# Attention and two expert layers on one core: rank products in the middle of the next slot, half-tile scores on all partitions, and the first table ahead of the branch's join

## The diff under test

The rank products of a tile move from the end of a slot to the middle of the next one (between the two products of a full tile, between the two transposes of a half tile), and `y_rows` moves from ahead of `y_of` to behind the dot products. The squares of a tile's `y_sb` are taken one slot later on ScalarE, behind the copy of the next rows. A half tile's `y_sb` is made on all 128 partitions, the lower and the upper copy the same; its dot products are four instead of eight, against a second table `emb_two` that holds four experts on the lower 64 partitions and four on the upper. This table is loaded on ScalarE's queue behind the third tile's rows. Scores, norm and row number go to a small buffer `y_pay`, which GpSimd copies to `y_row`. The first table of layer 0 is built inside both branches, ahead of their join.

```diff
+        emb_two = x_tok[:, :, :].rearrange("p j c -> p (j c)")[:, 0:E // 2 * DM]
+        s_emb_two = sem("s_emb_two")
...
                     nc.gpsimd.tensor_copy(y_row[:, 0:DM], y_sb).then_inc(L.yc, 1)
+                    pool.wait_ge(L.row, i + (1 + FIRST))
+                    hold_pool()
+                    nc.gpsimd.tensor_copy(y_row[:, DM:DM + E + 2], y_pay[:, :]).then_inc(L.yp, 1)
                     pool.wait_ge(L.yc, i + (1 + FIRST))
+                    pool.wait_ge(L.yp, i + (1 + FIRST))
                     pool.wait_ge(L.pos, i + (2 + FIRST))
...
+            def load_emb_halves():
+
+                act.wait_ge(x_binned, 1)
+                for at, es in ((0, slice(0, E // 2)), (UNIT, slice(E // 2, E))):
+                    act.dma_start(emb_two[at:at + UNIT, :],
+                                  expert_emb[es, :].rearrange("e d -> (e d)").partition_broadcast(UNIT))\
+                        .then_inc(s_emb_two, 16)
...
-                def high_sums(i):
-
+                def other_sums(i):
+
+                    act.wait_ge(L.sc, i + (1 + FIRST))
                     act.wait_ge(L.mm2, i + (1 + FIRST))
                     act.wait_ge(L.y, i + FIRST)
-                    nc.scalar.activation(tmp_b[0:UNIT, :], banks[4][UNIT:P, :], ACT.Copy).then_inc(L.yt, 1)
-
-                def squares(i):
-                    act.wait_ge(L.y, i + (1 + FIRST))
-                    act.wait_ge(L.row, i + FIRST)
+                    if n == 0:
+                        nc.scalar.activation(tmp_b[UNIT:P, :], banks[4][0:UNIT, :], ACT.Copy, scale=scale[0:UNIT, :])
+                    nc.scalar.activation(tmp_b[0:UNIT, :], banks[4][UNIT:P, :], ACT.Copy,
+                                         scale=scale[UNIT:P, :]).then_inc(L.yt, 1)
+
+                def squares_before(L, i):
+                    act.wait_ge(L.y, i + FIRST)
+                    act.wait_ge(L.row, i + (FIRST - 1))
                     nc.scalar.activation(y_sq, y_sb, ACT.Square, accum_out=y_norm[:, :]).then_inc(L.sq, 1)
...
+                if n == 0:
+                    squares_before(L, 1)
                 next_copy(2)
                 act.sem_inc(L.yt, 1)
+                fills(range(1, E // 2))
                 if n == 0:
-                    squares(1)
-                fills(range(1, E // 2))
+                    load_emb_halves()
...
                         next_copy(i + 1)
+                        if n == 0:
+                            squares_before(L, i)
                         act.sem_inc(L.yt, 1)
-                        if n == 0:
-                            squares(i)
                     with act.Fori(mid, end) as i:
                         relu_half(i)
                         gate_exps(i, e)
                         next_copy(i + 1)
-                        high_sums(i)
                         if n == 0:
-                            squares(i)
+                            squares_before(L, i)
+                        other_sums(i)
...
+                    if half:
+                        issue(V.reciprocal(scale[UNIT:P, :], g_tmp4[0:UNIT, 2:3]))
+                        V.reciprocal(scale[0:UNIT, :], g_tmp4[0:UNIT, 2:3]).then_inc(L.sc, 1)
+                    else:
+                        V.reciprocal(scale[:, :], g_tmp4[:, 2:3]).then_inc(L.sc, 1)
...
-                    chain(V.tensor_tensor(y_sb[0:UNIT, :], banks[4][0:UNIT, :], tmp_b[0:UNIT, :], ALU.add))
-                    V.tensor_scalar(y_sb[0:UNIT, :], y_sb[0:UNIT, :], scale[0:UNIT, :], None, ALU.mult).then_inc(L.y, 1)
+                    rows = P if n == 0 else UNIT
+                    V.scalar_tensor_tensor(out=y_sb[0:rows, :], in0=banks[4][0:rows, :], scalar=scale[0:rows, :],
+                                           in1=tmp_b[0:rows, :], op0=ALU.mult, op1=ALU.add).then_inc(L.y, 1)
...
-                def next_scores(i):
+                def next_scores(i, half):
 
                     dve.wait_ge(L.y, i + (1 + FIRST))
                     V.memset(pad_v[:, 0:1], 0.0)
                     ids = pay[:, bass.ds(i + 1, 1), 2 * E:2 * E + 1].rearrange("p o c -> p (o c)")
                     issue(V.tensor_scalar(r1[:, 4:5], ids, 0.0, None, ALU.is_gt))
-                    issue(V.tensor_tensor(pre1[:, :], pre1[:, :], hot1[:, :], ALU.add))
-                    for e in range(E):
-                        t_ = V.tensor_tensor_reduce(dot_out[e], y_sb, emb[:, e * DM:(e + 1) * DM], 1.0, 0.0,
+                    if half:
+                        dve.wait_ge(s_emb_two, 32)
+                    table, scored_here = (emb_two, E // 2) if half else (emb, E)
+                    for e in range(scored_here):
+                        t_ = V.tensor_tensor_reduce(dot_out[e], y_sb, table[:, e * DM:(e + 1) * DM], 1.0, 0.0,
                                                     ALU.mult, ALU.add, dot[:, e:e + 1])
                     chain(t_)
-                    dve.wait_ge(L.yc, i + (1 + FIRST))
-                    neg = y_row[:, DM:DM + E]
-                    chain(V.tensor_tensor(neg, dot[:, :], emb_inv, ALU.mult))
+                    y_rows(i)
+                    issue(V.tensor_tensor(pre1[:, :], pre1[:, :], hot1[:, :], ALU.add))
+                    dve.wait_ge(L.yp, i + FIRST)
+                    neg = y_pay[:, 0:E]
+                    few = E // 2
+                    if half:
+                        issue(V.tensor_tensor(neg[0:UNIT, 0:few], dot[0:UNIT, 0:few], emb_inv[0:UNIT, 0:few], ALU.mult))
+                        chain(V.tensor_tensor(neg[0:UNIT, few:E], dot[UNIT:P, 0:few], emb_inv[UNIT:P, few:E], ALU.mult))
+                    else:
+                        chain(V.tensor_tensor(neg, dot[:, :], emb_inv, ALU.mult))
                     chain(V.tensor_reduce(r1[:, 2:3], neg, AX.X, ALU.min))
...
                     dve.wait_ge(L.sq, i + (1 + FIRST))
-                    V.tensor_scalar(y_row[:, DM + E + 1:DM + E + 2], ids, 0.0, None, ALU.add)
-                    V.tensor_copy(y_row[:, DM + E:DM + E + 1], y_norm[:, :]).then_inc(L.row, 1)
+                    V.tensor_scalar(y_pay[:, E + 1:E + 2], ids, 0.0, None, ALU.add)
+                    V.tensor_copy(y_pay[:, E:E + 1], y_norm[:, :]).then_inc(L.row, 1)
...
-                    if n == 0:
-                        y_rows(i)
                     y_of(i)
...
                 attention_steps(dve, step, early_work)
+                tables(0, layers[0], Chain(dve, s_tab_fast))
...
+                if n == 1:
+                    tables(n, L, link)
...
-                def rank_rows(L, i):
-
-                    pe.wait_ge(L.hot, i + FIRST)
-                    pe.wait_ge(L.pos, i + FIRST)
+                def rank_rows(L, i, back=0):
+
+                    pe.wait_ge(L.hot, i + (FIRST - back))
+                    pe.wait_ge(L.pos, i + (FIRST - back))
...
-                    rank_rows(L, 0)
                 else:
                     w1, w2 = weights_here(E)
                     pe.wait_ge(layers[0].xt, end + (1 + FIRST))
                     first_full(L, 0, w1, turned=False)
+                    rank_rows(layers[0], end, 1)
                     pe.wait_ge(layers[0].y, end + FIRST)
 
                     def last_ranks():
                         rank_rows(layers[0], end)
                         counts([pre1[:, :], hot1[:, :]])
 
-                    second_full(L, 0, w2, last_ranks, 1)
+                    second_full(L, 0, w2, last_ranks, 2)
...
                         first_full(L, i, w1)
+                        if n == 0:
+                            rank_rows(L, i, 1)
                         second_full(L, i, w2)
-                        if n == 0:
-                            rank_rows(L, i)
                     with pe.Fori(mid, end) as i:
                         first_half(i, w1)
                         h_turn(i, 0)
+                        if n == 0:
+                            rank_rows(L, i, 1)
                         h_turn(i, 1)
                         second_half(i, w2, e)
-                        if n == 0:
-                            rank_rows(L, i)
```

More of the change, by code:

```diff
@@ L189, in attention_moe_moe @@
         hot1 = sb("hot1", [P, E])
+        y_pay = sb("y_pay", [P, E + 2])
         pre1 = sb("pre1", [P, E])
@@ L202, in attention_moe_moe @@
         s_iota = sem("s_iota")
+        s_tab_fast = sem("s_tab_fast")
+        s_tab_gen = sem("s_tab_gen")
         s_general = sem("s_general")
@@ L552, in __init__ @@
                 self.sq, self.yc, self.hot, self.rank, self.pos = s("sq"), s("yc"), s("hot"), s("rank"), s("pos")
-                self.row = s("row")
+                self.row, self.yp = s("row"), s("yp")
             def credit(self, eng, name):
@@ L559, in credit @@
                     "dve": [self.y, self.sc, self.pos, self.row, self.d, self.hot],
-                    "pool": [self.yc],
+                    "pool": [self.yc, self.yp],
                     "sp": [],
@@ L1098, in _ @@
                     fills(range(0, 1))
-                    squares(0)
                 else:
@@ L1102, in _ @@
```

(32 more changed lines are left out.)

## The computation

```python
a = attention(q, k, v)            # 4 x 8 heads x 768 x 64: 8 global + 96 local keys, ALiBi-like bias, float32
x = a.transpose(0, 2, 1, 3).reshape(3072, 512)

# layer 0: eight experts, the expert of a row by argmax of x @ w_gate
gate = softmax(x @ w_gate)[row, e];  eom = sigmoid(x @ w_output_gate)[row, e]
x = gate * eom * (relu(x @ w1[e]) @ w2[e])             # 512 -> 1024 -> 512

# layer 1: the expert by argmax of cosine similarity with expert_emb
xn = x / (norm(x) + 1e-6);  en = expert_emb / (norm(expert_emb) + 1e-6)
probs = softmax(xn @ en.T / tau);  e = argmax
out = probs[row, e] * (relu(x @ w1b[e]) @ w2b[e])
```

## Where the time went without the edit

| what | value |
|---|---|
| time, median of 3 runs | 1031.11 us (1031.1 to 1033.08) |
| profiled execution: own time, span in the trace | 1030.28 us, 1028.4 us |
| TensorE busy | 983.0 us (96%) |
| VectorE, ScalarE, GpSimd busy | 663.7, 341.3, 190.0 us |
| TensorE busy in 232 to 655 us (layer 0) | 412.25 of 423 us |
| TensorE busy in 655 to 1012 us (layer 1) | 355.09 of 357 us |
| slots of layer 0 | 22 full tiles, 11 half tiles (3 pairs, 5 single) |
| one dot product of `next_scores` (L1450) | 0.69 us, a new one each 0.61 us |
| VectorE idle between attention and its first table instruction (L1317) | 5.16 us, ended by "issue" |

### Profiler output for the unedited kernel

The page is one execution under the profiler, slowest core; times in us unless marked ns, Lnnn a source line. Parts: engine busy times, 40 slices in busy tenths (PEclk is TensorE's granted clock), DMA queues, the critical chain, the costliest instruction groups (busy, mean ns, idle before and its releaser), DMA issues.

```text
span 1028.4 us, 25270 instructions
## 1 busy us (share of the span) xinstructions
PE 983.0 (96%) x6666; PEld 688.8 (67%) x6666; DVE 663.7 (65%) x2707; ACT 341.3 (33%) x1087; POOL 190.0 (18%) x406
## 2 busy tenths in 40 slices
PE   4999999999999999999999998999999999999993
PEld 3788888877656757675767675665757665676771
DVE  6788888866887877688677768544454435435332
ACT  3877777744232222222222222012121212112111
POOL 1122222421122111122111132201110111111011
PEclk9999999999999999999999999999999999999997
DMA  9976658765133515151515150456524345211100
GB/s 175 228 177 149 154 144 229 276 246 148 43 112 118 188 43 189 42 187 44 190 40 195 42 201 23 88 194 209 186 82 160 95 137 189 55 32 40 37 20 14
DMA packets 148576, 131.65 MB, mean 128 GB/s; under 512 B 96204, under 2 KB 121100, under 8 KB 146320
## 3 DMA queue, kind: packets, MB, share of 16 engines
q1 hardware_dynamic: 123136, 51.42, 21.8%
q10 hardware_dynamic: 17376, 57.75, 15.3%
q0 software_dynamic: 7984, 21.56, 6.0%
HBM read 102.52 MB, written 26.92 MB: 126 GB/s over the span
## 4 chain that ended last, share of the span: by engine, by line
PE 50%; issue 24%; DMA 12%; POOL 5%; DVE 4%; POOLq 1%; ACT 1%; SPq 0%; ACTq 0%; DVEq 0%
PE bank L1634 13%; PE bank L1644 13%; DMA bins<-q_in,sidx 11%; PE bank L1528 7%; PE bank L1580 5%; PE bank L1619 4%; PE bank L1756 4%; PE bank L1732 3%; POOL q_in L878 3%; POOL pad_p L821 2%; PE bank L1546 1%; DMA bins<-x_tok,sc_i 1%; DMA gates_w<-n_moe_w_output_gate_dram 1%; PE bank L1740 0%; POOL x_g L657 0%
## 5 line engine op out<-in xcount | busy, mean ns | idle before, releaser
L1634 PEld LDWEIGHTS bank<-x_gt,w_sb 128*128 128x128 f32 x1856 | 210.3, 192 | 8.3 <-issue 8.2
L1634 PE MATMUL bank<-x_gt,w_sb 128*128 128x128 f32 x1856 | 214.3, 277 | 0.1
L1644 PE MATMUL bank<-w_sb,h_t 128*128 128x512 f32 x464 | 204.2, 593 | 0.1
L821 POOL TENSOR_TENSOR pad_p<-zeros 128x1 f32<-128x1 f32 x159 | 34.8, 219 | 764.5 <-DVE y_two L1424 229.6
L1644 PEld LDWEIGHTS bank<-w_sb,h_t 128*128 128x128 f32 x464 | 86.2, 191 | 97.1 <-issue 96.6
L1049 ACT ACTIVATE h_t<-bank 128x256 f32<-128x256 f32 x168 | 61.5, 383 | 248.2 <-PE bank L1634 238.2
L1288 DVE STREAM_TRANSPOSE x_st<-x_g 128x512 f32<-128x512 f32 x66 | 73.1, 1108 | 53.1 <-DMA pay<-bins 42.4
L1634 PEld LDWEIGHTS bank<-x_gt,kv 128*128 128x128 f32 x832 | 94.2, 192 | 5.2 <-issue 3.5
L1634 PE MATMUL bank<-x_gt,kv 128*128 128x128 f32 x832 | 95.9, 276 | 0.8 <-ACT x_gt L987 0.8
L1644 PE MATMUL bank<-kv,h_t 128*128 128x512 f32 x208 | 93.4, 602 | 0.0
L1086 ACT ACTIVATE y_two<-y_two 128x512 f32<-128x512 f32 x32 | 20.2, 631 | 189.6 <-DVE y_two L1424 149.7
(11 more groups left out here) (206 smaller groups left out, 1359.5 us busy)
## 6 DMA issues: line engine op xcount, KB each, us to landing
w_sb<-in_moe_w_dram ACTq DMA_DIRECT2D x18, 2048.0 KB, 11.3
kv<-in_moe_w_dram ACTq DMA_DIRECT2D x8, 2048.0 KB, 8.5
x_g<-bins SPq DMA_DIRECT2D x388, 32.0 KB
w_sb<-in_moe_w_dram SPq DMA_DIRECT2D x4, 2048.0 KB, 15.4
q_in<-in_q_dram SPq DMA_DIRECT2D x24, 256.0 KB, 3.8
kv<-in_k_dram SPq DMA_DIRECT2D x24, 256.0 KB, 4.5
kv<-in_v_dram SPq DMA_DIRECT2D x24, 256.0 KB, 3.4
kv<-in_moe_w_dram SPq DMA_DIRECT2D x2, 2048.0 KB, 13.4
```

The source lines that it names most:

```text
L821: return nc.gpsimd.tensor_tensor(pad_p[:, at:at + 1], zeros[:, 0:1], zeros[:, 0:1], ALU.add)
L1634: m_ = T.matmul(banks[k][:, f * P:(f + 1) * P], w1[:, c * FF + at:c * FF + at + P], x_gt[:, c, :], start=(c == 0), stop=(c == KC - 1))
L1644: m_ = T.matmul(banks[4][:, :], h_t[:, c, :], w2[:, c * DM:(c + 1) * DM], start=(c == 0), stop=(c == FC - 1))
```

## Measured

The kernel needs nearly the same time, 0.34% more.

| | before | changed |
|---|---|---|
| median | 1031.11 us (13 runs) | 1035.03 us (13 runs) |
| profiled execution: own time, span | 1030.28, 1028.4 us | 1034.51, 1032.9 us |
| mean granted TensorE clock | 0.993 | 0.986 |

The ratio of changed to before is 1.0034, with a 95% interval of 1.0024 to 1.0043: the change makes the kernel slower by about 3.5 us (3.9 us between the medians). The forecast of 1026 us is 9 us off, and outside its range of 1018 to 1034 us.

A forecast was written before the change was run, and what follows sets the result against it. The prediction took TensorE to bound the kernel, losing time at layer 0's half tiles. Gains of about 15 us less about 10 us of new stalls gave a net of some 5 us: 1026 us, range 1018 to 1034 us.

The forecast's parts named there:

- The sum of gains: Half tiles and layers' border: up to 3.2 us per pair, 0.6 us per single half tile, 2.5 us of waits; about 15 us.
- three pairs: Pairs of half tiles in layer 0: up to 3.2 us gained for each.
- five single half tiles: Half tiles standing alone: about 0.6 us gained for each.
- That half tiles lose time to eight dots, late squares and rank products at the slot's end: Layer 0 half slots: dots about 5 us, squares delaying the next ReLU 0.77 us, rank products about 0.5 us each.
- That full slots cost the same with the rank products in the middle: Full slots: rank products cost the same in either place, so no gain or loss there.
- The net is some 5 us: Whole kernel: about 15 us gained less about 10 us of new stalls leaves some 5 us faster.
- The early table: Layer 0's first table, built ahead of the join: at most 0.5 us gained, since VectorE pays its jump later.
- The cycle from one `y_sb` to the next: Dots, positions, scatter with copy, scaling: 12.4 us for a full tile, 10 us for a half; fits only a full slot.
- 0.8 us at each of seven ends of experts: New stall from later scatter and copy at expert ends, part of about 10 us given back, with 1.5 us per pair.
- 2.5 us of waits around the layers' border: Waits around the border between layers 0 and 1 would go: 2.5 us gained.
- The way to the other side: Scatter and copy cycle costs TensorE 2.5 us at each of eight experts: about 1036 us; slower by over 0.2% had chance 0.20.

## Review

### Why the prediction was wrong

**The main cause.** The change gains 7.2 us in the middle of layer 0 and loses 4.1 us ahead of it and 7.7 us behind it. In each of the two places VectorE waits for rows that come late, and the sum of the forecast has neither wait.

**The first loss** is the load of the second table: 1 MB on ScalarE's queue at 252.6 us, while the rows of the fourth slot are on their way. VectorE turned them at 260.9 us instead of 256.2 us. The dots stand behind this turn, and the positions now stand behind the dots, so that the first scatter into layer 1's bins went out at 268.5 us instead of 250.2 us; TensorE waited 2.08 us ahead of the first pair of half tiles. With this load alone moved 19 us later, the kernel took 1030.94 us beside 1032.00 us for the kernel before (ratio 0.9992, against 1.0034 for the change). That takes back the whole measured loss over the kernel before. The Trainium skill says in "DMA: Bandwidth & Descriptors", section "Issuing engines are not separate DMA queues", that transfers started by ScalarE, SyncE and GpSimd run on the same 16 DMA engines and interleave; this case's trace agrees, with the rows of SyncE's queue 4.7 us later beside ScalarE's load.

**The second and larger loss, at the layers' border,** is why the expected gain did not come even so. The load of layer 1's first two tiles waits for a scatter, and that scatter now waits for positions that come behind the dots: it went out at 611.90 us instead of 606.88 us. The load ended at 622.4 us instead of 617.3 us, while TensorE reached the last half tile 3.5 us sooner. VectorE's turn of the rows waited 9.25 us for it, and TensorE 3.15 us. With this load one tile earlier, besides the table's later load, the kernel took 1024.86 us (ratio 0.9929), 6.5 us less than with the table's load alone. What it gives by itself was not run. Moving GpSimd's copy ahead of that load, which I had held for the cause, brought nothing (ratio 1.0025).

**Point by point.**

- The sum of gains was put at 15 us: three pairs, five single half tiles and the border. The two later pairs gave 3.0 and 2.0 us and four single half tiles 0.6 to 0.9 us each (7.2 us in all, since the first full tile of an expert became 0.1 us longer); the first pair gave nothing and the border took. That half tiles lose time to eight dots, late squares and rank products at the slot's end, and that the change takes this away, was right. Single half tiles went from 8.95 us (327.22 to 336.17 us) to 8.17 us (331.44 to 339.61 us), the second pair from 19.53 to 16.53 us.
- That full slots cost the same with the rank products in the middle was right: 14.46 us before, 14.46 us after (399.83 to 414.29 us); only the first one of an expert went from 14.47 to 14.57 us.
- The step that failed is the sum that ends in "The net is some 5 us". It priced the second table at nothing: it had a term for the dots that the table saves and none for its 1 MB, nor for what stands behind the rows that it delays (4.1 us lost ahead of the end of the first pair). And it entered the layers' border with the wrong sign, as is said below (7.7 us lost).
- The early table was put at "at most 0.5 us" of gain. VectorE entered the slots 2.3 us later, since it was idle for 5.59 us ("issue") behind the table, where before it was idle for 5.16 us ahead of it. With the table put back alone the kernel took 1033.31 us (ratio 1.0016, against 1.0034), but the first pair ended at the same time (302.38 against 302.32 us); whether it is a cost is not settled.
- The cycle from one `y_sb` to the next was right in size: 12.4 us forecast for a full tile, 12.3 and 11.8 us measured (268.60, 280.94 and 292.73 us with the table's load moved). But what it costs was put in the wrong place: "0.8 us at each of seven ends of experts". Single half tiles between full ones lost nothing, although the scatters beside weight loads took 6.0 to 6.8 us, and the two later pairs lost 0.2 and 1.2 us against two slots of 8.17 us, where 1.5 us was put down for each. The late scatters cost in the first slots and at the layers' border, where the next layer's tiles, positions and table hang on them.
- "2.5 us of waits around the layers' border" as a gain was the opposite of what came: TensorE's waits there are 3.15, 0.74, 2.02 and 2.08 us, where before none was over 1.23 us. Giving the last positions their own buffer took away VectorE's wait of 2.5 us, but moved the time by no more than the runs can show (ratio 0.9923, against 0.9929).
- The way to the other side was named as the cycle costing 2.5 us at every expert, with 1036 us. The measured 1035.03 us came near it by luck, since the loss came by another road.
- Left out altogether: after the waits TensorE was slow for a while. In the changed kernel this adds up to 8.5 us (five stretches of products, each some 1.7 us longer than elsewhere) on top of the waits. The kernel before has one such stretch, at the layers' border: 12 matmuls of the second product in 7.09 us (at 641.32 us), where 12 of 16 in 7.03 us would be 5.3 us. The 6.7 us between the two are more than the 3.5 us by which the change is slower.

**What stays open.** The first pair takes 20 us even with the rows in time, while the later two take 16.5 and 17.6 us. The trace shows the way: with the table's load moved, the first scatter into layer 1's bins still goes out at 264.43 us instead of 250.22 us, each `y_sb` waits for GpSimd's copy behind it, and ScalarE waits 4.89 us for VectorE's `scale` ahead of the second half tile's ReLU, for which TensorE waits 1.61 us. This wait of ScalarE is new with the change, and the forecast left it out; no run takes it apart. Open, too, is whether the table ahead of the join costs 2 us or nothing, and what the load at the border costs without the other.

### What to carry to other kernels

A shorter chain on an engine that has slack in most slots pays only where that engine sets the end; look at the first slots and at the border of the stages, where rows, tables and loads hang on the moved work, before you sum over the middle. A new load is not free because its queue is idle: ask which transfers are under way at that moment and which engine stands behind them. And moving a result's last step later moves everything that waits for its landing, even in code that the diff does not touch.

### What the runs showed of the hardware

- The granted TensorE clock fell after short waits. In the changed kernel the mean is 0.81 in 273 to 282 us, behind a wait of 2.08 us, and 0.93 in 282 to 300 us (part of these stretches at 1.2 GHz, the rest at 2.4). The products behind the waits took 8.83 instead of 7.11 us and 5.35 instead of 3.65 us. The rows give the stretch and its length, the busy us and instructions of TensorE, its weight loads, VectorE, ScalarE and GpSimd, then the granted clock, the DMA share and GB/s:

```profile
273.00:282.00 9.00, 8.39 (x16) 3.54 (x16) 8.06 (x35) 0.72 (x2) 1.21 (x2) 0.81 0.10 20
282.00:300.00 18.00, 16.09 (x108) 8.17 (x108) 13.61 (x50) 7.46 (x22) 3.24 (x10) 0.93 0.24 59
```

- It does not always fall. The kernel with the second table's load moved and the one with the last positions in their own buffer have nearly the same waits in the first pair: 1.61 and 0.95 us, and 1.44 and 1.19 us. In 294 to 302 us the clock is 0.79 in the first and 1.00 in the other. In the kernel with the copy moved alone, a wait of 2.06 us at the place of the 2.08 us above left the clock at 1.00 in 273 to 282 us, and the product behind it took 7.13 us. One such stretch is worth 1.7 us, half of the spread of the five runs with the last positions in their own buffer (1020.97 to 1024.46 us).
- GpSimd's copy of `y_sb` took 0.95 us in the mean before and 0.62 us now, and the last two dots of a tile 0.83 us before and 0.69 us now. The copy used to run beside VectorE's dots, which read two tensors, and each held the other up: a copy took 1.09 us beside a dot of 1.09 us, at 636.68 and 637.23 us. The Trainium skill says in "SBUF — State Buffer", section "SBUF: two separate sides", that VectorE instructions with two inputs there and GpSimd share one pair of ports as an exclusive lock; the two traces agree.
